# All first eight weight chunks during attention, last logits summed from PSUM, routing work reordered

### What is the reference?

```python
# attention: B, H, S, D = 2, 8, 768, 64
for t in range(S):
    state = gamma * state + k[:, :, t] (outer) v[:, :, t]
    y[:, :, t] = scale * q[:, :, t] @ state
x = y.transpose(0, 2, 1, 3).reshape(1536, 512)
# layer 1: 8 experts, D = 512, F = 1024
do_compute = x @ w_skip > 0
logits = x[do_compute] @ w_gate
e_idx = argmax(logits); gate_w = softmax(logits)[e_idx]
y[mask] = gate_w[mask, None] * (maximum(xc[mask] @ w1[e], 0) @ w2[e])
out[do_compute] = xc + y            # the others keep x
# layer 2: the same kind of routing over all tokens, 8 new experts,
# at most `capacity` = 384 tokens of an expert, in order of token; the rest gives 0
out[i] = gate_w[i] * (maximum(x[i] @ w1[e], 0) @ w2[e])
```

### What was edited?

All eight first chunks are sent during attention, the seventh and eighth after `o_done` 15 and 16. The last step's partial logits are no longer copied by ScalarE: VectorE sums the other three parts and adds the last straight from PSUM, and ScalarE copies the last rows after that. The transposes of the second layer's routing weights move from behind the first five `keep_clock` calls to before the last `turn_rows`; the wait for their copy moves behind `map_first`. The gates of layer one move from before the token ids to behind them, and get their own exponentials (`ex1`). On GpSimd, the waits for the stored rows stand before the wait for the ids, the waits for the late gathers are reordered, and most of the final waits stand before the last two scatters.

```diff
--- before.py
+++ after.py
@@ -23,7 +23,7 @@
 HP = H // 2
 HC = CH // 2
 FIRST_WEIGHTS = 9
-WEIGHTS_DURING = 6
+WEIGHTS_DURING = 8
 STEPS = B * 2 * HP
 NL = 1 + 2 * E
 SPLIT = 2
@@ -96,7 +96,7 @@
 LATE_AT = 96
 NP = 3
 LATE = 2
-BODY_STEPS = 86
+BODY_STEPS = 89
 
 
 def program(nc, q_cols, k_cols, k_rows, v_rows, w_route, moe_w1, moe_w2, moe2_w1, moe2_w2, capacity, consts, out):
@@ -136,6 +136,7 @@
         best = sb("best", [P, G])
         top = sb("top", [P, G])
         ex = sb("ex", [P, G, E])
+        ex1 = sb("ex1", [P, G, E])
         hot = sb("hot", [P, G, E])
         hot_b = sb("hot_b", [P, G, E], BF16)
         over = sb("over", [P, MAXW])
@@ -494,9 +495,8 @@
                 for m in range(8):
                     if m < WEIGHTS_DURING:
                         sp.wait_ge(o_done, FIRST_WEIGHTS + m)
-                    elif m == WEIGHTS_DURING:
-                        hold(sp, gathered[0], r * 96 + 16)
                     load_part(jobs[m // 4], m % 4)
+                hold(sp, gathered[0], r * 96 + 16)
                 sp.wait_ge(w_stored, 16)
                 sp.wait_ge(chunk_used[1], r * RUN + 2)
                 sp.dma_start(w_wide[:].rearrange("p e d -> p (e d)"), w_next.rearrange("e d -> (e d)").partition_broadcast(P)
@@ -589,9 +589,9 @@
             with pool.Fori(0, win.reg) as r:
                 jobs = jobs_of(r)
                 late = jobs[E + SPLIT:]
-                hold(pool, ids_ready[0], r + 1)
                 for i in range(4):
                     pool.wait_ge(rows_stored[i], 16 + 16 * B)
+                hold(pool, ids_ready[0], r + 1)
                 for job in jobs[0:4]:
                     gather_first(job)
                 pool.wait_ge(extra_stored, 32)
@@ -605,11 +605,11 @@
                     elif ahead < E + SPLIT:
                         gather_idle(jobs[ahead])
                     scatter_first(job, r * E + (job.at + 1))
-                hold(pool, ids_ready[1], r + 1)
                 for a in range(2):
                     hold(pool, yo_free[a], r * 176 + 64)
+                hold(pool, turned, late[0].n)
+                hold(pool, ids_ready[1], r + 1)
                 for job in late[0:3]:
-                    hold(pool, turned, late[0].n)
                     gather_late(job)
                 hold(pool, dropped_found, r + 1)
                 for g in range(G):
@@ -630,15 +630,16 @@
                             scatter_late(done, t)
                 last = late[E - 1]
                 nc.gpsimd.drain()
+                for a in range(2):
+                    hold(pool, next_free[a], r * 64 + 64)
+                hold(pool, idle_stored, r * 32 + 32)
+                hold(pool, dropped_stored, r * 192 + 192)
+                hold(pool, yo_free[0], r * 176 + 176)
                 hold(pool, block_scaled, r + 1)
                 scatter_late(last, 0)
                 hold(pool, y_taken, last.n + 2)
                 scatter_late(last, 1)
-                for a in range(2):
-                    hold(pool, yo_free[a], r * 176 + 176)
-                    hold(pool, next_free[a], r * 64 + 64)
-                hold(pool, idle_stored, r * 32 + 32)
-                hold(pool, dropped_stored, r * 192 + 192)
+                hold(pool, yo_free[1], r * 176 + 176)
                 pool.sem_inc(all_stored, 1)
 
 
@@ -667,7 +668,10 @@
                 if hp == 0 and k >= 2:
 
                     act.wait_ge(logits_copied, k - 1)
-                nc.scalar.copy(lg_parts[:, k % 2, hp], both[:, :, P:]).then_inc(parts_copied, 1)
+                if n == STEPS - 1:
+                    act.wait_ge(logits_copied, 2 * B)
+                else:
+                    nc.scalar.copy(lg_parts[:, k % 2, hp], both[:, :, P:]).then_inc(parts_copied, 1)
 
                 act.wait_ge(rows_stored[2 * half + hp // 2], b * 16 + 16)
                 nc.scalar.copy(rows[:, half, :, hp * P:(hp + 1) * P], both[:, :, 0:P]).then_inc(rows_copied, 1)
@@ -697,7 +701,7 @@
 
                 g0, g1 = ((0, EARLY), (EARLY, G))[part]
                 act.wait_ge(shifted[0], part + 1)
-                nc.scalar.activation(ex[:, g0:g1], below[:, g0:g1], ACT.Exp).then_inc(exp_done[0], 1)
+                nc.scalar.activation(ex1[:, g0:g1], below[:, g0:g1], ACT.Exp).then_inc(exp_done[0], 1)
 
             for dst, src, landed in ((k_in, k_rows, k_landed), (v_in, v_rows, v_landed)):
                 act.dma_start(dst[:, 0, 0:HC].rearrange("p c a d -> p (c a d)"), src[0, 0, :, 0:HC * 2 * D]).then_inc(landed[0], 16)
@@ -872,6 +876,19 @@
                 nc.vector.tensor_reduce(logits[:, k * HC:(k + 1) * HC, 0:NL], lg_parts[:, k % 2].rearrange("p h c n -> p c n h"),
                                         AX_X, ALU.add).then_inc(logits_copied, 1)
 
+            def sum_first_parts(k):
+
+                dve.wait_ge(parts_copied, HP * k + HP - 1)
+                route.step(nc.vector.tensor_reduce(logits[:, k * HC:(k + 1) * HC, 0:NL],
+                                                   lg_parts[:, k % 2, 0:HP - 1].rearrange("p h c n -> p c n h"), AX_X, ALU.add))
+
+            def add_last_part(k):
+
+                both = ps_r[:, 0:HC * (P + NL)].rearrange("p (c w) -> p c w", c=HC)
+                dve.wait_ge(rows_done, STEPS)
+                nc.vector.tensor_tensor(logits[:, k * HC:(k + 1) * HC, 0:NL], logits[:, k * HC:(k + 1) * HC, 0:NL], both[:, :, P:],
+                                        ALU.add).then_inc(logits_copied, 1)
+
             def over_e(x):
                 return repeat(x, 2, E)
 
@@ -901,13 +918,12 @@
                 chain.step(nc.vector.tensor_tensor(hot[:], hot[:], expert, ALU.mult))
                 chain.step(nc.vector.tensor_reduce(tmp2[:], hot[:], AX_X, ALU.min))
 
-            def gates(dst, g0, g1, chain, done, value):
-
-                gs = slice(g0, g1)
+            def gates(dst, exps, chain, done, value):
+
                 dve.wait_ge(done, value)
-                chain.step(nc.vector.tensor_reduce(total[:, gs], ex[:, gs], AX_X, ALU.add))
-                chain.step(nc.vector.tensor_scalar(total[:, gs], total[:, gs], 1e-9, None, ALU.add))
-                chain.step(nc.vector.reciprocal(dst[:, gs], total[:, gs]))
+                chain.step(nc.vector.tensor_reduce(total[:], exps[:], AX_X, ALU.add))
+                chain.step(nc.vector.tensor_scalar(total[:], total[:], 1e-9, None, ALU.add))
+                chain.step(nc.vector.reciprocal(dst[:], total[:]))
 
             def ranks(g0, g1, chain, done):
 
@@ -978,7 +994,8 @@
             ranks(0, EARLY, route, 1)
             dve.wait_ge(rank_ready[0], 1)
             place(slots0, P, rank, range(0, EARLY), slots_ready[0])
-            sum_logits(2 * B - 1)
+            sum_first_parts(2 * B - 1)
+            add_last_part(2 * B - 1)
             dve.wait_ge(logits_copied, 2 * B)
             choose(EARLY, G, route)
             dve.wait_ge(hot_ready[0], 2)
@@ -986,7 +1003,6 @@
             ranks(EARLY, G, route, 2)
             dve.wait_ge(rank_ready[0], 2)
             place(slots0, P, rank, range(EARLY, G), slots_ready[0])
-            gates(gate, 0, G, route, exp_done[0], 2)
 
             def split(job, c):
 
@@ -1104,7 +1120,7 @@
 
             def idle_gates(chain):
 
-                gates(gate2, 0, G, chain, idle_exp, r + 1)
+                gates(gate2, ex, chain, idle_exp, r + 1)
                 gate_parts(gate2, chain)
                 nc.vector.tensor_tensor(idle_carried[:], repeat(vals[:], 3, SPLIT), repeat(idle_in[:], 2, NV), ALU.mult
                                         ).then_inc(idle_carried_ready, 1)
@@ -1150,7 +1166,7 @@
 
             def late_gates(chain):
 
-                gates(gate2, 0, G, chain, exp_done[1], r + 1)
+                gates(gate2, ex, chain, exp_done[1], r + 1)
                 gate_parts(gate2, chain)
                 carry_gates(carried2_g, hot10[:, :, 0:E], gates_carried[1])
                 chain.step(nc.vector.tensor_tensor(idle_kept[:], idle_in[:], repeat(keep[:], 2, SPLIT), ALU.mult))
@@ -1185,6 +1201,7 @@
                 chain = Chain(dve, body_link, r, BODY_STEPS)
                 dve.wait_ge(slots_mapped[0], r + 1)
                 find_ids(1, slot_id0, ids_ready[0], chain)
+                gates(gate, ex1, chain, exp_done[0], 2)
                 gate_parts(gate, chain)
                 carry_gates(carried_g, hot_b[:], gates_carried[0])
                 dve.wait_ge(gates_mapped[0], r + 1)
@@ -1340,6 +1357,12 @@
                                      start=True, stop=True)
                 last.then_inc(rows_done, 1)
 
+            def turn_w():
+
+                for hp in range(HP):
+                    last = pe.transpose(ps_t[0:E, hp * P:(hp + 1) * P], iw[:, hp, P + 1 + E:], ident)
+                last.then_inc(w_turn, 1)
+
             def count_before(g0, g1):
 
                 pe.wait_ge(hot_ready[0], 1 if g0 == 0 else 2)
@@ -1368,14 +1391,13 @@
                     count_before(0, EARLY)
                 if 1 <= s <= STEPS:
                     past_outputs(s - 1)
```

(7 more changed lines are left out.)

### What did one profiled run look like?

One profiled execution on the slowest core, in us unless ns is written; L12 is line 12 of the kernel. 1 busy time (PEld: TensorE's weight loads), 2 busy tenths in 40 slices (PEclk: granted clock), 3 DMA queues, 4 the chain that ended last, 5 costly groups with the idle time before them and its releaser, 6 DMA issues.

```text
span 389.7 us, 7547 instructions
## 1 busy us (share of the span) xinstructions
PE 375.5 (96%) x2864; PEld 340.5 (87%) x2864; DVE 267.0 (68%) x517; ACT 171.4 (44%) x217; POOL 100.0 (26%) x82
## 2 busy tenths in 40 slices
PE   4999999989999999999999999999999999999994
PEld 3888888778999899889989989989989899898983
DVE  2877778573999899999886748664484636647340
ACT  2344543525245324533533556545444655446410
POOL 1010000140341334142505888603022130010202
PEclk9999999999999999999999999999999999999999
DMA  7999999279999999999902289977666476430100
GB/s 278 354 378 383 322 339 317 57 256 406 388 388 389 391 375 362 328 341 354 348 2 79 72 296 314 358 265 263 183 242 244 156 260 216 134 132 1 54 0 36
DMA packets 56675, 98.04 MB, mean 252 GB/s; under 512 B 8628, under 2 KB 20788, under 8 KB 56512
## 3 DMA queue, kind: packets, MB, share of 16 engines
q1 hardware_dynamic: 46480, 82.90, 60.0%
q0 software_dynamic: 5088, 11.05, 8.3%
q10 hardware_dynamic: 5072, 3.61, 3.2%
HBM read 89.58 MB, written 12.68 MB: 262 GB/s over the span
## 4 chain that ended last, share of the span: by engine, by line
PE 94%; DMA 2%; ACT 1%; issue 1%; DVE 0%; POOL 0%; SPq 0%; ACTq 0%; POOLq 0%; DVEq 0%
PE ps_h L1426 40%; PE ps_y L1461 31%; PE ps_s L1293 4%; PE ps_u L1305 3%; PE ps_r L1339 3%; PE ps_o L1326 3%; PE ps_y L1473 3%; PE ps_t L1395 3%; PE ps_o L1318 2%; DMA table<-in_consts 1%; DMA xg<-x_rows,slot_id 1%; PE ps_h L1281 1%; PE ps_e L1386 0%; ACT o_t L661 0%; POOL out L582 0%
## 5 line engine op out<-in xcount | busy, mean ns | idle before, releaser
L994 DVE TENSOR_TENSOR w_lo<-raw,w_hi 128x2048 fp32r<-128x2048 f32 x48 | 109.2, 2286 | 22.0 <-ACT w_hi L735 21.7
L735 ACT CAST w_hi<-raw 128x2048 fp32r<-128x2048 f32 x48 | 90.7, 1905 | 6.9 <-PE ps_y L1461 6.0
L1426 PE MATMUL ps_h<-x_f,raw 128*128 128x128 f32 x768 | 89.0, 276 | 0.8 <-ACT x_f L740 0.8
L1426 PEld LDWEIGHTS ps_h<-x_f,raw 128*128 128x128 f32 x768 | 88.0, 192 | 1.9 <-issue 1.0
L1005 DVE SCALAR_TENSOR_TENSOR h_lo<-ps_h,h_hi 128x512 fp32r<-128x512 f32 x48 | 33.0, 688 | 56.7 <-ACT h_hi L744 56.7
L1461 PE MATMUL ps_y<-w_hi,h_hi 128*128 128x512 f32 x176 | 71.4, 406 | 0.0
L744 ACT ACTIVATE h_hi<-ps_h 128x512 fp32r<-128x512 f32 x48 | 28.7, 598 | 95.1 <-PE ps_h L1426 95.1
L1461 PE MATMUL ps_y<-w_hi,h_lo 128*128 128x512 f32 x176 | 69.0, 392 | 0.0
L1461 PE MATMUL ps_y<-w_lo,h_hi 128*128 128x512 f32 x176 | 68.7, 390 | 0.0
L538 POOL DMA_INDIRECT xg<-x_rows,slot_id x22 | 33.0, 1498 | 133.8 <-issue 79.0
L1461 PEld LDWEIGHTS ps_y<-w_hi,h_lo 128*128 128x128 f32 x176 | 33.1, 188 | 7.2
(11 more groups left out here) (181 smaller groups left out, 411.6 us busy)
## 6 DMA issues: line engine op xcount, KB each, us to landing
raw<-in_moe_w SPq DMA_DIRECT2D x64, 1024.0 KB, 7.6
q_t<-in_q_cols SPq DMA_DIRECT2D x16, 192.0 KB, 6.0
k_t<-in_k_cols SPq DMA_DIRECT2D x16, 192.0 KB, 6.2
x_rows<-rows ACTq DMA_DIRECT2D x8, 384.0 KB, 6.1
k_in<-in_k_rows SPq DMA_DIRECT2D x15, 192.0 KB, 6.5
v_in<-in_v_rows SPq DMA_DIRECT2D x15, 192.0 KB, 6.5
w_wide<-w_next SPq DMA_DIRECT2D x1, 2048.0 KB, 14.7
table<-in_consts SPq DMA_DIRECT2D x3, 192.0 KB, 5.1
```

What stands on the lines that cost most here:

```text
L735: nc.scalar.copy(w_hi[c], raw[:, 4 * job.par + c, :]).then_inc(hi_done[c], 1)
L994: nc.vector.tensor_tensor(w_lo[c], raw[:, 4 * job.par + c, :], w_hi[c].bitcast(F32), ALU.subtract).then_inc(lo_done[c], 1)
L1426: last = pe.matmul(dst, wt[:, kk * QF + fb * P:kk * QF + (fb + 1) * P], xt[:, kk, :], start=(kk == 0 and z == 0), stop=(kk == KD - 1 and z ...
```

### What were the times without the change?

| | |
|---|---|
| median of 3 runs | 391.01 us (390.54 to 391.88) |
| profiled execution | 391.54 us, its span 389.7 us |
| busy: PE, DVE, ACT, POOL | 96%, 68%, 44%, 26% |
| chain that ended last: PE, DMA, ACT, issue | 94%, 2%, 1%, 1% |
| last attention outputs on PE end | 69.16 us |
| last partial logits summed on VectorE | 71.02 us, for 0.51 us |
| first slot map on PE | 74.52 to 74.98 us |
| first token ids formed on VectorE (found_id) | from 75.31 us, 0.17 us |
| first gather of rows (xg) issued; in flight | 76.81 us; 3.80 us |
| first expert matmul | 82.07 us |
| last scatter (out) on GpSimd | 386.01 us, for 0.97 us |

### What happened to the run time?

Change in run time: +1.2%.

| | before | after |
|---|---|---|
| median of 12 runs | 390.84 us (389.94 to 391.88) | 396.75 us (391.69 to 397.87) |
| ratio, 95% interval | 1 | 1.0122 (1.0103 to 1.0142): slower |
| profiled execution, its span | 391.54, 389.7 us | 396.75, 394.9 us |
| last partial outputs (`ps_r`) done on PE | 70.75 us | 69.98 us |
| last row store in flight | 2.7 us | 6.49 us |

The ratio compares the means of the runs in the fast state; one of the 12 after, of 397.87 us, counts as slow.

A forecast was written before the change was run, and what follows sets the result against it. TensorE was taken to bound the kernel, with 94% of the chain of waits. From 391.0 us, 0.35 before the first gather and 0.4 at the end were subtracted, giving about 390.3 us, range 389.3 to 391.6.

The forecast's parts named there:

- this collision: Before the first gather: the eighth chunk overlaps the last row store, landing about 75.5 and leaving 0.2 to 0.5 of 1.0 us.
- worst case: Last row store: takes the full 5.4 us from 71.6, gather starts near 78.0, 1.2 us late; time 391.8 us.
- The start of the gather: After attention: 75.8 instead of 76.81 from the reordering, then delayed by the row store to 76.3 to 76.6.
- The reordered routing work: Between attention and first gather: transposes 0.44, gates about 0.3, GpSimd's row-store waits about 0.25; together 1.0 us sooner.
- The final waits: At the end, after the last scatter's store has landed: three held waits go away, some 0.15 us each, about 0.4 us.
- sending weights earlier removed no wait in the expert stage: Expert stage: no weight load stands in the chain of waits, so sending chunks seven and eight earlier removes no wait.

### Why was the prediction wrong?

I forecast 390.3 us, range 389.3 to 391.6; it was 396.75.

**The main cause.** The seventh and eighth weight chunks, now sent during attention, keep the DMA queues full just when the last attention rows are stored, and the first gather cannot start before these rows are in HBM. The store took 6.49 us instead of 2.7. With only the two chunks added to the kernel before, the time rose to 394.2 us from 391.0; with everything else of the change kept and one chunk less sent early it was 389.9. One chunk alone in the eighth's place made the store 3.77 us and the time 391.07, so it takes both. It is not the bytes in front of the store: 0.89 MB of weights moved during the flight of 6.49 us and 0.76 MB during that of 3.77. The longer one has a tail of about 3 us in which the DMA engines were busy for 0.30 of the time. Why a part of the rows lags is not shown.

**The step that failed.** The forecast saw this collision and sized it wrongly. It let the store land at about 75.5 us, a flight of 3.9 us, and took 5.4 us, the flight of an earlier store, as the worst case. That earlier store had 0.40 MB of weights beside it. The forecast named the eighth chunk alone; the seventh, issued at 65.1 us, landed only at 73.3, after the store had been issued at 70.87, and the store landed at 77.36. Even the forecast's own worst case, 391.8 us, lay outside its range. The start of the gather moved by +2.4 us against the end of attention, where the forecast had -0.2 to -0.5 and, at worst, +1.2.

The Trainium skill, page "DMA: Bandwidth & Descriptors", section "Queues, rings and completion order", says that each DMA engine takes turns between the queues it has work for, a packet at a time. The trace of the changed kernel bears that out only in part. From 71.8 to 72.6 us the weights' queue moved 0.29 MB and the store's queue nothing, though in the kernel before the first rows moved 0.8 to 0.9 us after the issue of the store. From 72.6 to 74.3 us both moved, 0.20 and 0.33 MB.

**What was missing: the delay had followers.** The forecast priced a late gather by its delay alone. Two more losses came behind it, each shown by taking it out of the changed kernel, which took 396.75 us:

- The gather instruction on GpSimd took 2.72 us instead of 1.11, since VectorE's first weight splits (`w_lo`, two SBUF inputs) had started 0.56 us before it. With these splits held until the rows had landed, it took 1.11 us, the gather's flight fell from 5.08 to 3.46, and the time to 393.4 us. The Trainium skill, page "SBUF — State Buffer", section "SBUF: two separate sides", says that VectorE and GpSimd share a port pair, which a VectorE instruction with two SBUF inputs holds to its end against a GpSimd instruction that reads SBUF. The trace agrees: `w_lo` has two such inputs, the gather instruction reads its row numbers (`slot_id`) from SBUF, and it ended only 1.0 us after the first split had.
- TensorE then waited 4.8 us for the gather. Its granted clock fell to 0.50, the lower of its two levels, and the first job's hidden matmuls took 9.55 us instead of 7.41. With the wait filled by dummy matmuls they took 7.41 again and the time was 394.9 us. The page "TensorE: Matmul & The Clock Gate" of the Trainium skill, section "What's actually happening", calls 1.2 GHz the idle level; the trace agrees, with 0.50 after a stretch in which TensorE was busy for 0.81 of 4 us.

With both taken out the kernel took 393.7 us. The two overlap: a shorter gather also shortens the wait that costs the clock. The other edits made the late store dearer, 396.75 against 394.2 us. In the order of before, TensorE waited for ScalarE's copy of the turned weights (1.7 us, since ScalarE itself was held for 2.81 us by a DMA issue into full queues), which by chance put the splits behind the gather instruction. It also brought the granted clock to 0.57 from 78 to 82 us, but that fell on the dummy matmuls, and the clock was back at 1.00 before the first job. With that wait moved behind the first slot map, the gather instruction ran into the splits and the low clock into the first job. That explanation rests on the traces and on the two runs above; the wait was not moved by itself.

**What was right.** The reordered routing work is worth about what was forecast once the store is on time. With seven chunks sent early the first gather started 0.88 us sooner after the last attention matmul, where 1.0 was said, and the first expert matmul 1.15 us sooner. The store and the gather were then no longer in the chain, which ran through the gates and the dummy matmuls instead. The final waits gave 0.41 to 0.44 us, where 0.4 was said. Of the sum of both, 1.6 us, 1.1 showed in the medians with seven chunks (389.93 against 391.00). And sending weights earlier removed no wait in the expert stage, as said: the jobs follow each other 13.1 to 13.5 us apart in both kernels.

**What stays open.** With six chunks early and all else changed the median was 390.42 us, 0.5 above that with seven, although both profiled executions show the same gain. The intervals of the two ratios overlap (0.9976 to 1.0008 and 0.9958 to 0.9984), so this may be nothing. Open too are the cause of the store's thin tail, and how much moving the one wait costs by itself.

### What carries over to other kernels?

Before a prefetch is moved earlier, look for the small transfer that something waits for, and look at the DMA engines while it is in flight: here loads that nobody needed yet held up a 384 KB store, and one chunk fewer turned 5.9 us of loss into 1.1 us of gain. The queued bytes alone are no measure: 0.89 and 0.76 MB of weights went with flights of 6.49 and 3.77 us. Price a delay together with what it runs into: the slower engine beside it, and a TensorE wait after which the clock falls (here 4.8 us). An accidental wait can keep two things apart, so check what it separates before taking it out.

### What did the runs show of the hardware that was not expected?

- GpSimd's gather instruction took 1.0 to 1.1 us alone. One issued 0.56 us into a `w_lo` of 2.28 us took 2.72: it ended at 81.20, that is 1.0 us after this first split had ended (80.20), and beside the second one. The same holds for the first four gathers of every run: each instruction issued 0.16 us or more into a split ended 0.87 to 1.01 us after that split, so one took 3.00 us (78.44, split from 78.28, with the eighth chunk after the store). An instruction that began within 0.04 us of a split's start was not slowed (1.00 us at 78.62 beside a split from 78.58, with seven chunks). In the Trainium skill the section on SBUF named above has the pair held for the whole of an instruction; here the rest of the gather instruction and the second split ran side by side, and the one did not visibly wait for the other.
- A DMA issue on ScalarE's queue is not always short: the 12 KB store of logits held ScalarE for 0.81 us in the kernel before and for 2.68 us in the changed one. Full DMA engines alone do not do it: with the seventh chunk in the eighth's place they were full as well, and it took 1.06 us.
- A weight chunk beside a gather lengthened its flight to 5.03 us with the instruction still at 1.11 us; with the same instruction time and no chunk the flight was 3.46 to 3.80 us.
- The time became unsteady: 391.69 to 397.87 us in 12 runs, where the kernel before spread over 2 us. The run of 391.69 had a mean clock of 0.998, that of 396.75 one of 0.990: whether the wait costs the clock differs from run to run. The clock's cost in the profile (2.14 us in the first job, 0.46 in the transposes) is about half of the 5.1 us between these two runs; the rest is not shown, as only the run of 396.75 was profiled.
- The length of a wait did not tell by itself whether the clock falls: after one of 1.7 us (only the eight chunks added to the kernel before) it was 0.50 from 79 to 81 us, and after one of 2.7 us (splits held until the gather) it stayed at 1.00.
